# Attention: the value products of two query tiles joined under one load of the values

**Trace summary.** How to read it: one execution, slowest core, us unless ns; L and a number is a source line. 1 busy time by engine, 2 the same in 40 slices (tenths; PEclk the granted TensorE clock), 3 DMA queues, 4 the chain that set the end, 5 groups by cost and what they waited for, 6 DMA issues and landing times.

```text
span 959.3 us, 17421 instructions
## 1 busy us (share of the span) xinstructions
PE 940.9 (98%) x6382; PEld 858.1 (89%) x6382; DVE 646.8 (67%) x966; ACT 549.1 (57%) x1011; POOL 283.3 (30%) x280
## 2 busy tenths in 40 slices
PE   8999999899999999999999999999999999999997
PEld 5766676689999999999999999998899988999986
DVE  5777777775647466464867648877778868676543
ACT  4555555566644476445866457656577565665433
POOL 0143314625510056001550015650045620155100
PEclk9999999999999999999999999999999999999999
DMA  6464645426311362114421243231163321423022
GB/s 124 124 161 115 155 122 140 111 80 188 100 55 56 117 179 78 61 51 153 144 78 56 55 154 122 88 99 50 53 196 98 90 66 45 132 81 98 21 67 66
DMA packets 157889, 96.62 MB, mean 101 GB/s; under 512 B 65264, under 2 KB 141168, under 8 KB 157808
## 3 DMA queue, kind: packets, MB, share of 16 engines
q1 hardware_dynamic: 156464, 94.96, 34.3%
q10 hardware_dynamic: 1344, 0.56, 0.3%
HBM read 81.27 MB, written 14.22 MB: 100 GB/s over the span
## 4 chain that ended last, share of the span: by engine, by line
PE 82%; DVE 6%; ACT 4%; DMA 3%; issue 3%; POOL 1%; SPq 0%; ACTq 0%; DVEq 0%
PE ps L1202 32%; PE ps L1315 18%; PE ps L1327 12%; PE ps L1178 4%; PE ps L1185 4%; PE ps L1172 4%; PE ps L1160 2%; DMA wop<-in_moe_w_gate 1%; PE ps L1192 1%; DMA wop<-in_moe_w_in 1%; PE ps L1377 1%; ACT wHL L625 1%; DVE wHL L931 1%; DVE prob L850 1%; DVE pT L863 1%
## 5 line engine op out<-in xcount | busy, mean ns | idle before, releaser
L1202 PE MATMUL ps<-xt,wHL 128*128 128x384 f32 x1440 | 255.1, 326 | 1.4 <-ACT u L675 1.4
L1202 PEld LDWEIGHTS ps<-xt,wHL 128*128 128x128 f32 x1440 | 237.0, 189 | 2.1 <-ACT u L675 2.0
L1202 PE MATMUL ps<-xb,wHL 128*128 128x384 f32 x1080 | 198.9, 327 | 1.6 <-DVE col L1003 1.3
L476 POOL TENSOR_TENSOR wop<-wop 128x256 f32<-128x256 f32 x60 | 55.4, 924 | 464.8 <-DMA wop<-in_moe_w_val 224.5
L1315 PE MATMUL ps<-uHL,wo 128*128 128x384 f32 x1152 | 189.2, 326 | 0.3 <-DVE uHL L1037 0.2
L1315 PEld LDWEIGHTS ps<-uHL,wo 128*128 128x128 f32 x1152 | 187.2, 189 | 1.4 <-issue 0.9
L1202 PEld LDWEIGHTS ps<-xb,wHL 128*128 128x128 f32 x1080 | 178.7, 189 | 5.0 <-DVE col L1003 4.5
L723 ACT ACTIVATE uHL<-u 128x768 fp32r<-128x768 f32 x84 | 70.6, 840 | 136.9 <-PE ps L1315 75.0
L1037 DVE TENSOR_TENSOR uHL<-u,uHL 128x768 fp32r<-128x768 f32 x84 | 80.4, 957 | 101.2 <-ACT uHL L723 101.2
L1327 PE MATMUL ps<-wo,uHL 128*128 128x512 f32 x648 | 141.5, 379 | 0.3 <-DVE uHL L1037 0.3
L1327 PEld LDWEIGHTS ps<-wo,uHL 128*128 128x128 f32 x648 | 122.0, 189 | 18.4 <-DVE uHL L1037 1.5
(11 more groups left out here) (119 smaller groups left out, 1149.4 us busy)
## 6 DMA issues: line engine op xcount, KB each, us to landing
wo_raw<-in_moe_w_out SPq DMA_DIRECT2D x84, 256.0 KB, 2.7
wop<-in_moe_w_in SPq DMA_DIRECT2D x48, 256.0 KB, 3.2
wop<-in_moe_w_gate SPq DMA_DIRECT2D x36, 256.0 KB, 3.3
wop<-in_moe_w_val SPq DMA_DIRECT2D x36, 256.0 KB, 3.2
xr<-x_scratch SPq DMA_DIRECT2D x12, 384.0 KB, 4.9
x_scratch<-x2sb SPq DMA_DIRECT2D x6, 768.0 KB, 3.3
xr<-x_scratch SPq DMA_DIRECT2D x6, 768.0 KB, 8.0
out_x<-osb SPq DMA_DIRECT2D x17, 256.0 KB, 3.5
```

The costliest lines, as they stand in the source:

```text
L1202: mm = pe.matmul(ps[:, bank, 0:N], wHL[n % 2][:, k, b, i * P:(i + 1) * P], alternate(x[:, a, i]), start=start and i == 0 and m == 0, stop= ...
```

**Starting point.**

- median of three runs: 962.58 us (958.4 to 963.62)
- profiled execution, own time: 961.14 us
- profiled execution, span: 959.3 us
- TensorE busy: 940.9 us, 98% of the span
- VectorE busy: 646.8 us, 67%
- ScalarE busy: 549.1 us, 57%
- chain of work that ended last: TensorE 82%, VectorE 6%, ScalarE 4%
- attention, 50 to 100 us: TensorE, VectorE, ScalarE busy: 48.61, 38.27, 28.77 of 50 us
- granted TensorE clock, 50 to 100 us: 1.00

**Task.**

```python
# attention: 4 batches x 8 heads, 576 tokens, 64 columns a head; blocks of 64 tokens, block-causal mask
scores = scale * np.matmul(q, k.transpose(0, 1, 3, 2))
scores = np.where(block_i >= block_j, scores, -1e9)
attn = np.exp(scores - scores.max(-1)); attn = attn / (attn.sum(-1) + 1e-9)
x = np.matmul(attn, v)                  # float32, then laid out as 2304 tokens x 512
h = x @ w_in                            # then h * tanh(softplus(h)) @ w_out
xn = x / rms(x) * rms_g                 # second layer
out = (silu(xn @ w_gate) * (xn @ w_val)) @ w_out2
```

**Patch.** The value product of tile 3 leaves the fourth slot of its pair and is done together with that of tile 2, in the first slot of the next pair, after that slot's scores. The transposed probabilities of the two tiles lie side by side in one buffer, tile 2 ahead of tile 3 for each block of 128 keys. For the three blocks of keys that both tiles see, one matrix product of 256 columns takes the place of two of 128; the fourth block has 128 columns. Counts of the semaphores follow.

```diff
-        pT2 = sb("pT2", [P, 2, 3, P], at=attn)
-        pT3 = sb("pT3", [P, 2, 4, P], at=attn)
+        pT32 = sb("pT32", [P, 2, 4, 2, P], at=attn)
...
 def load_v(g):
-                need(sp, pv_done, 4 * (g - 2) + 4)
+                need(sp, pv_done, 3 * (g - 2) + 3)
...
                 # ScalarE, end of a pair
-                probT_out(g, 1, pT2[:, 0], ring(g, PT2A))
+                probT_out(g, 1, pT32[:, 0, 0:3, 0], ring(g, PT2A))
...
 def x_out(g):
-                dve.wait_ge(pv_done, 4 * g + 3)
+                dve.wait_ge(pv_done, 3 * g + 2)
...
 def x_last_out(g):
-                dve.wait_ge(pv_done, 4 * g + 4)
+                dve.wait_ge(pv_done, 3 * g + 3)
...
                 # VectorE, end of a pair
-                    probT_out(g, 0, pT3[:, 0], ring(g, PT3A), 0)
-                    probT_out(g, 0, pT3[:, 1], ring(g, PT3B), 1)
+                    probT_out(g, 0, pT32[:, 0, :, 1], ring(g, PT3A), 0)
+                    probT_out(g, 0, pT32[:, 1, :, 1], ring(g, PT3B), 1)
                     row_max(g, 3)
-                    probT_out(g, 1, pT2[:, 1], ring(g, PT2B), 1)
+                    probT_out(g, 1, pT32[:, 1, 0:3, 0], ring(g, PT2B), 1)
...
 def pv(g, t):
-                        rhs = pT0[:, p] if t == 0 else pT[t][:, p, j]
+                        rhs = pT1[:, p, j] if t else pT0[:, p]
...
+            def pv_wide(g):
+                for j in range(4):
+                    t = 2 + j // 3
+                    for p in range(2):
+                        mm = pe.matmul(ps[64 * p:64 * p + 64, PVB, P * t:4 * P], raw_v[g % 2][:, j, p, :],
+                                       pT32[:, p, j, t - 2:2].rearrange("p a b -> p (a b)"), start=j == 0, stop=j >= 2,
+                                       skip_group_check=True)
+                return mm
...
                 # TensorE, first slot
                 if last:
                     pe.wait_ge(pT_out, n + 3)
                     pe.wait_ge(pT_act, 2 * g - 1)
-                    pv(g - 1, 2).then_inc(pv_done, 1)
+                    need(pe, x_summed, g - 1)
+                    pe.wait_ge(v_in[(g - 1) % 2], 48 * ((g - 1) // 2 + 1))
+                    pv_wide(g - 1).then_inc(pv_done, 1)
...
                 # TensorE, fourth slot
                 if cur:
                     scores(g, 3)
-                    need(pe, x_summed, g)
-                    pe.wait_ge(v_in[g % 2], 48 * (g // 2 + 1))
-                    pe.wait_ge(pT_out, n + 8)
-                    pv(g, 3).then_inc(pv_done, 1)
                     need(pe, x_last, g)
+                    pe.wait_ge(pT_out, n + 7)
                     pe.wait_ge(exp_done, 4 * g + 2)
                     probT(g, 2, 0, ring(g, PT2A), 0).then_inc(pT_ps, 1)
+                    pe.wait_ge(pT_out, n + 8)
                     probT(g, 2, 1, ring(g, PT2B), 0).then_inc(pT_ps, 1)
```

More of the change, by code:

```diff
@@ L170, in build @@
         prob = {0: prob0, 1: prob1, 2: prob2, 3: prob3}
-        pT = {0: pT0, 1: pT1, 2: pT2, 3: pT3}
         mlp = ExitStack()
```

**Estimate beforehand.** The prediction took TensorE to bound the attention stage. A saving of 2.4 us and waits of 3.5 us made about 1 us more, so 963.4 us, range 959.5 to 968.0.

**Effect.** The kernel needs nearly the same time, 0.44% more.

The changed kernel took 964.97 us (median of 12 runs) against 961.10 us of the kernel before (12 runs): a ratio of 1.0044, with a 95% interval of 1.0028 to 1.0061 (the two medians alone would give 1.0040). That is 2.7 to 5.9 us more, the middle 4.2. So it is slower, by about half a per cent.

A forecast was written before the change was run, and what follows sets the result against it.

The forecast's parts named there:

- TensorE bounds the attention: Attention stage: TensorE works with hardly a gap, about 11.94 us per pair of heads; VectorE and ScalarE wait for it.
- Waiting point and copy: Before the joint product: it would want to start at 103.60 us, but ScalarE's 384-key copy ends at 103.77.
- The wait: TensorE before the joint product: some 0.2 us with the signal, perhaps 0.25, per pair; 3 to 4 us in all.
- The saving: Joint value product: 1.68 us in place of 1.02 and 0.81, 0.15 us less per pair, 2.4 us for 16.
- about 9 ns for each instruction: Value products: columns cost nearly everything, and each instruction adds only some 9 ns; 28 instructions become 16.
- 64 ns for an instruction: Value products: an instruction of 128 columns takes 64 ns, by 1.02 us for 16.
- the sum: Whole kernel: -2.4 us saved plus 3.5 us of waiting, about 1 us more, in the noise.
- The stronger slowdown that was named: Empty TensorE restarts slowly, 0.5 us each stall: -2.4 + 8 gives 968.2 us; slower by over 0.5% had chance 0.17.
- within 0.5%: Whole kernel: time stays within 0.5% of the kernel before, chance 0.72.

The follow-up runs named there:

- the later one: Changed kernel and three variants measured on one chip against 29 runs of the kernel before (median 960.51 us); the changed kernel stood at 1.0064.
- the repeat: The changed kernel once more, nothing altered, on the same chip as the three variants, against the kernel before: 967.23 us, ratio 1.0064, 6 runs.

**Why the prediction was right in direction and range, and short in size.**

The change joins the value products of the 384-key and the 512-key tile into one run, and it makes TensorE wait. Each was also measured without the other. The table has the time from one pair of heads to the next, in pairs in which TensorE does not also wait for VectorE's normalisation, and the whole time against the kernel before (the change by its first comparison, the others by the later one):

| products of the two tiles | wait for the copy | pair, us | ratio (95%) |
|---|---|---|---|
| in two slots (before) | none | 11.94 | 1 |
| joined (the change) | 0.27 us | 12.12 | 1.0044 (1.0028 to 1.0061) |
| joined, copy earlier | none | 11.77 | 0.9994 (0.9975 to 1.0013) |
| apart, 512 keys first | none | 11.79 | 0.9982 (0.9968 to 0.9996) |
| apart, 384 keys first | 0.27 us | 12.13 | 1.0041 (1.0024 to 1.0057) |

The main cause of the slowdown is the wait. The change takes the product of the 512-key tile (1.02 us) from its old place in front of the next pair's scores, so that the joint product comes due before ScalarE's copy of the transposed 384-key tile is there, and TensorE, which bounds the attention, stands still once in each pair. Putting that copy one place earlier in ScalarE's list, with the joint product kept, took the pair from 12.12 to 11.77 us and the ratio from 1.0044 to 0.9994. With the products apart, exchanging their order alone took the wait away or brought it back: 11.79 and 12.13 us, 959.77 and 965.16 us.

- That TensorE bounds the attention and that the change takes 1.02 us of work from the time in which this copy is made was foreseen, and it is what happened: by the trace before, the product was to want its operands at 103.60 us and get them at 103.77. In the trace after, the same pair lies 0.69 us later; the product was due at 104.29, the copy ended at 104.46, and the product started at 104.56. Waiting point and copy lay where the forecast had put them; another 0.10 us passed from the end of the copy to the start of the product.
- The wait was put at 0.2 to 0.25 us, 3 to 4 us in all, and this is the step that was too small. The gap is 0.27 us, and its price 0.35. TensorE's timelines, before and after, from the next scores to the product behind them:

```profile
103.52 1.10 PE L1172 MATMUL ps<-kT,qT 64*128 64x512 f32 x4
104.55 0.88 PE L1185 MATMUL ps<-pT,raw_v 128*64 128x128 f32 x12
```

```profile
103.18 1.10 PE L1170 MATMUL ps<-kT,qT 64*128 64x512 f32 x4
104.56 1.73 PE L1191 MATMUL ps<-pT,raw_v 128*64 128x256 f32 x16 [0.27 <-issue]
```

  From start to start that is 1.38 us with the gap and 1.03 before. Without a wait the next group starts about 0.07 us before the modelled end of the last one, and a stalled engine loses this overlap. Over 15 pairs the term is 15 x 0.35 = 5.3 us, and the last pair adds 0.6 (11.19 against 10.56 with the copy earlier).
- The saving was put at 0.15 us a pair, and 0.17 came. That was luck, since its reason was wrong. The forecast took about 9 ns for each instruction that the joining does away with. But with the products apart, 28 instructions back to back, they took 1.68 us, and the joint product of 16 took 1.67: the joining gives 0.01 to 0.02 us a pair. What gave the rest is that two runs of products became one. 12, 16 and 28 instructions of 128 columns took 0.81, 1.02 and 1.68 us, which is about 0.054 us for each and 0.16 us besides for each run. The forecast had spread that fixed part over the instructions; the 0.81 us for 12, which its own rows showed, did not fit its 64 ns for an instruction.
- The loads of values that are saved had been hidden. Loads in the stretch from 30 to 165 us, of the joint product without the wait and then of the products apart (x count, busy us, mean ns, idle before):

```profile
L1191 PEld LDWEIGHTS ps<-pT,raw_v 128*64 128x64 f32 x192 | 12.7, 136 | 14.3 <-DVE pT L861 9.1
```

```profile
L1190 PEld LDWEIGHTS ps<-pT,raw_v 128*64 128x64 f32 x336 | 18.1, 137 | 9.1 <-issue 9.1
```

  The products apart have 5.4 us more of load time in those 12 pairs, and each pair is only 0.02 us longer. The Trainium skill, "TensorE: Matmul & The Clock Gate", Part 2 (Step-by-step), says that the next tile's weights load while this tile's product runs; the trace agrees, by these numbers.
- What the fixed 0.16 us of a run consists of was not tried. It is not peculiar to these products, which fill half of the array's columns each, two at a time: the transposes, over the full width, have it too. TensorE's timeline of the kernel before:

```profile
99.07 1.09 PE L1178 MATMUL ps<-ident,prob 128*128 128x128 f32 x8
100.00 0.60 PE L1145 MATMUL ps<-ident,raw_k 128*128 128x128 f32 x4
100.53 1.19 PE L1160 MATMUL ps<-kT,qT 64*64 64x512 f32 x8
...
102.67 0.88 PE L1178 MATMUL ps<-ident,prob 128*128 128x128 f32 x6
103.48 0.20 PE L1168 MATMUL ps<-mask 64*128 64x64 bf16 x2
```

  From the first start to that of the next kind of work, 6 transposes took 0.81 us and 12 from two lines of the kernel 1.46, so 0.108 us each and again 0.16 for the whole run. The fixed part thus goes with a change of the kind of product. The Trainium skill, "TensorEngine Tiling (Array Packing)", Key Properties, says that a change of the tiling mode drains TensorE; a fixed price for each run fits that, but no run here varied the mode alone.
- By the pairs, the wait of 5.3 + 0.6 us less the saving of 15 x 0.17 + 0.27 us makes 3.1 us more, where the sum had about 1; the measured change is 2.7 to 5.9. The later measurement of 1.0064 is higher than the pairs explain; what the rest is was not settled. The stronger slowdown that was named, a slow restart with 0.5 us for each stall, came only in part: a stall cost 0.35 us, 0.08 of it beyond the gap.
- That the time of 964.97 us lies near the forecast of 963.4 is in part luck. The forecast added some 0.8 us to a median of three runs, 962.58, which twelve runs put at 961.10; the measured change, 4.2 us, is some four times the forecast one. And "within 0.5%" held by little: the first comparison gave 0.44%, the later one 0.64%.

**What to carry to other kernels.**

On an engine that is full, price a move by what the moved work stood in front of: list the operands of the next work in its place, and the time when the last of them is ready, because a gap can cost more than the profile shows of it (0.27 us of gap cost 0.35). Where such a wait appears, look first at the order in the producer's list; one exchanged line took this one away. And before joining instructions to save loads, find out whether the loads were on the path: here it was one run of products in place of two that saved time, not fewer loads.

**What was not expected of the hardware.**

- A run of value products or of transposes costs about 0.16 us beside its columns, whatever its length: 0.81 us for 12 value products, 1.02 for 16, 1.68 for 28, and for transposes 0.81 us for 6 and 1.46 for 12.
- VectorE's normalisation of the last tile, 0.52 us in undisturbed pairs, took 2.31 us beside a GpSimd operation of 2.75 us. The timelines of VectorE and GpSimd of the changed kernel:

```profile
108.23 0.52 DVE L848 TENSOR_SCALAR prob<-prob,rinv 128x576 f32<-128x576 f32 x1
...
181.20 2.31 DVE L848 TENSOR_SCALAR prob<-prob,rinv 128x576 f32<-128x576 f32 x1
```

```profile
180.45 2.75 POOL L483 TENSOR_TENSOR xt<-xr,zero 128x1536 fp32r<-128x1536 f32 x1
```

  It ends about 0.3 us after the GpSimd operation does (183.51 and 183.20). All normalisations over 0.6 us, in all the traces, lie beside a GpSimd operation, but some that overlap one take 0.52 us, and no run here moved the GpSimd work, so that the cause is not shown. In three to five pairs of an execution TensorE then waits for the normalisation, 1.7 us here and 2.4 us in the repeat, so that these pairs must be left out when pairs of two kernels are compared.
